# One TensorE visit per attention unit, three units in flight, in the MLP phase of a fused linear-attention, MLP and mixer kernel

### What does this kernel compute?

```python
def _attn_ref(q, k, v, alpha) -> np.ndarray:
    B, H, S, D = q.shape
    state = np.zeros((B, H, D, D), dtype=np.float32)
    y = np.zeros_like(q)
    for t in range(S):
        state = alpha[:, :, t, :, None] * state + np.einsum('bhd,bhe->bhde', k[:, :, t], v[:, :, t])
        y[:, :, t] = np.einsum('bhd,bhde->bhe', q[:, :, t], state)
    return y.astype(np.float32)

def _moe_ref(x, U, V, w_ch1, w_ch2) -> np.ndarray:
    xt = x.transpose(0, 2, 1)
    h = xt @ U @ V
    u = x + h.transpose(0, 2, 1)
    ch = np.maximum(u @ w_ch1, 0.0) @ w_ch2
    return (u + ch).astype(np.float32)
```

### Which lines change?

In the MLP phase each unit's work on TensorE is gathered in one visit. Group k, in every second slot from slot 2, does the first output half of unit k-2, the scores of unit k, the state update of unit k-1 and the second output half of unit k-2; ten groups serve eight units. The waits that stood at the head of each visit stand before the last third of the down projection ahead of it (`group_ready`); two waits stay inside a group. In a PSUM bank fewer matmuls carry the start flag. The three visits of `pe_lr` move from slots 1, 2, 3 to 3, 5, 7 (not for the last batch). ScalarE, VectorE and GpSimd get the order that goes with it; GpSimd's low weight parts are dealt out anew. Four input units are loaded ahead of the first MLP batch in place of two, and the raw copy of U is allocated behind the tiles of the hidden layer.

```diff
@@ -118,11 +118,11 @@
             uL.append(sm(f"uL{h}", [P, DM_TILES, HALF], F32R))
 
         v_raw = u_t[1][:].rearrange("p k n -> p (k n)")[:, 0:SEQ]
-        u_raw = [u_t[1][:, DM_TILES - 1, 0:CPH * 3 * RANK], sm("u_raw", [P, CPH * 3 * RANK])[:]]
-        u_three = [x.rearrange("p (c n) -> p c n", c=CPH) for x in u_raw]
         v_hi = uH[1][:].rearrange("p k n -> p (k n)")[:, 0:SEQ]
         hidH = [sm(f"hidH{i}", [P, HALF], F32R) for i in range(2)]
         hidL = [sm(f"hidL{i}", [P, HALF], F32R) for i in range(2)]
+        u_raw = [u_t[1][:, DM_TILES - 1, 0:CPH * 3 * RANK], sm("u_raw", [P, CPH * 3 * RANK])[:]]
+        u_three = [x.rearrange("p (c n) -> p c n", c=CPH) for x in u_raw]
...
@@ -390,25 +390,28 @@
         def pe_scores(pe, b, u):
             n, s = UNITS * b + u, u % 2
             i, j = score_banks(b, u)
-            pe.wait_ge(S["k_end_done"], n + 1)
-            pe.wait_ge(S["q_rel_done"], n + 1)
-            wait(pe, S["updates_done"], updates_before(b, u - 1) if first_batch(b) and u else updates_before(b, u))
-            if not first_batch(b):
-                wait(pe, S["y_done"], n - 1 if u else n)
-            if u == 0 and not first_batch(b):
-                pe.wait_ge(S["u_done"], 2 * LR_HALF * b)
+            if first_batch(b):
+                pe.wait_ge(S["k_end_done"], n + 1)
+                pe.wait_ge(S["q_rel_done"], n + 1)
+                wait(pe, S["updates_done"], updates_before(b, u - 1) if u else 0)
             for c in range(CPH):
                 for p in range(2):
                     for h, ps in ((0, bank[i]), (1, bank[j])):
                         g = 2 * c + p
                         last = nc.tensor.matmul(ps[side(p), Q_STEP * c:Q_STEP * (c + 1)], k_end[s][rows(h), sub(g)],
-                                                q_slot(u)[rows(h), g, :], start=True, stop=True)
+                                                q_slot(u)[rows(h), g, :], stop=True, skip_group_check=True,
+                                                start=first_batch(b) or c == 0 and (h == 0 or u < 2))
             return last
 
         def act_k_nat(act, b, u):
             n = UNITS * b + u
             act.wait_ge(S["scores_ready"], n + 1)
-            wait(act, S["ds_ready"], n - 1)
+            if first_batch(b):
+                wait(act, S["ds_ready"], n - 1)
+            else:
+                wait(act, S["ds_ready"], n if u else n - 1)
+                if u > 1:
+                    act.wait_ge(S["y_ready"], n - 1)
             nc.scalar.activation(k_nat[u % 2][:], scored_ps(b, u)[:, :, :, 0:HEAD_DIM], ACT.Copy
                                  ).then_inc(S["k_nat_done"], 1)
 
@@ -416,6 +419,8 @@
             n = UNITS * b + u
             dve.wait_ge(S["scores_ready"], n + 1)
             dve.wait_ge(S["k_nat_done"], n + 1)
+            if not first_batch(b) and u:
+                dve.wait_ge(S["updates_done"], updates_before(b, u))
             wait(dve, S["y_ready"], n - 1)
             both = causal[:, None, None, :].to_broadcast([P, 2, CPH, SUB])
             nc.vector.tensor_tensor(probs[u % 2][:], scored_ps(b, u)[:, :, :, HEAD_DIM:], both, ALU.mult
@@ -424,9 +429,10 @@
 
         def pe_state(pe, b, u):
             n, s = UNITS * b + u, u % 2
-            pe.wait_ge(S["k_nat_done"], n + 1)
-            pe.wait_ge(S["mask_done"], n + 1)
-            pe.wait_ge(S[f"v_in{u}"], 16 * (b + 1))
+            if first_batch(b):
+                pe.wait_ge(S["k_nat_done"], n + 1)
+                pe.wait_ge(S["mask_done"], n + 1)
+                pe.wait_ge(S[f"v_in{u}"], 16)
             for c in range(CPH):
                 for p, (i, at) in enumerate(update_places(b, u)):
                     cols = slice(at + HEAD_DIM * c, at + HEAD_DIM * (c + 1))
@@ -436,7 +442,8 @@
                         last = nc.tensor.matmul(bank[i][HEAD_ROW * h:HEAD_ROW * h + wide, cols],
                                                 k_nat[s][side(p), :, :, :].rearrange("p h c n -> p (h c n)")[:, at:at + wide],
                                                 v_sb[u][side(p), c, HEAD_DIM * h:HEAD_DIM * (h + 1)],
-                                                start=True, stop=True)
+                                                stop=True, skip_group_check=True,
+                                                start=first_batch(b) or c == 0 and u == (0 if p else UNITS - 1))
             last.then_inc(S["ds_ready"], 1)
 
         def updates_before(b, u):
@@ -449,6 +456,8 @@
                 nc.scalar.activation(updates[1][0:PAIR_ROWS, :, 1], state[0][0:PAIR_ROWS, :, PLACES - 1], ACT.Copy
                                      ).then_inc(S["updates_done"], 1)
             act.wait_ge(S["ds_ready"], n + 1)
+            if not first_batch(b) and u:
+                act.wait_ge(S["y_ready"], n)
             wait(act, S["st_done"], n - 1)
             place = updates[s][0:PAIR_ROWS, :, 2:PLACES].rearrange("p n (c s) -> p n c s", s=2)
             nc.scalar.activation(place, updates_ps(b, u), ACT.Copy).then_inc(S["updates_done"], 1)
...
@@ -469,8 +478,8 @@
         def pe_output_first(pe, b, u):
             n, s = UNITS * b + u, u % 2
             y0, y1 = (bank[i] for i in y_banks(b))
-            pe.wait_ge(S["st_done"], n + 1)
             if first_batch(b):
+                pe.wait_ge(S["st_done"], n + 1)
                 wait(pe, S["y_done"], n)
             for c in range(CPH):
                 for p in range(2):
@@ -499,19 +509,46 @@
                                             start=False, stop=True, skip_group_check=True)
             last.then_inc(S["y_ready"], 1)
 
-        def pe_settled(pe, b, u):
-            n = UNITS * b + u
-            pe.wait_ge(S["scores_ready"], n + 1)
+        def group_ready(pe, b, k):
+            n = UNITS * b + k
+            if k < UNITS:
+                pe.wait_ge(S["k_end_done"], n + 1)
+                pe.wait_ge(S["q_rel_done"], n + 1)
+            if 0 < k <= UNITS:
+                pe.wait_ge(S["k_nat_done"], n)
+                pe.wait_ge(S["mask_done"], n)
+                pe.wait_ge(S[f"v_in{k - 1}"], 16 * (b + 1))
+            if k > 1:
+                pe.wait_ge(S["st_done"], n - 1)
+                pe.wait_ge(S["updates_done"], updates_before(b, k - 1))
+            if k > 2:
+                pe.wait_ge(S["y_done"], n - 2)
+            if k <= LR_HALF:
+                pe.wait_ge(S["u_done"], 2 * LR_HALF * (b - 1) + LR_HALF + k)
+
+        def banks_left(pe, b, k):
+            n = UNITS * b + k
             pe.wait_ge(S["k_nat_done"], n + 1)
             pe.wait_ge(S["mask_done"], n + 1)
-
-        def half_count(b, u):
-            return UNITS + b if not first_batch(b) else u + 1
-
-        def pe_output(pe, b, u):
-            pe_output_first(pe, b, u).then_inc(S["half_done"], 1)
-            pe.wait_ge(S["half_done"], half_count(b, u))
-            pe_output_second(pe, b, u)
+            if k > 0:
+                pe.wait_ge(S["updates_done"], updates_before(b, k))
+            if k > 1:
+                pe.wait_ge(S["y_done"], n - 1)
+
+        def pe_group(pe, b, k):
+            n = UNITS * b + k
+            if k > 1:
+                pe_output_first(pe, b, k - 2).then_inc(S["half_done"], 1)
+            if k < UNITS:
+                pe_scores(pe, b, k).then_inc(S["scores_ready"], 1)
+            if k > 1:
+                pe.wait_ge(S["half_done"], n - 1)
+            if 0 < k <= UNITS:
+                pe_state(pe, b, k - 1)
+            if 1 < k < UNITS:
+                pe.wait_ge(S["scores_ready"], n + 1)
+            if k > 1:
+                pe_output_second(pe, b, k - 2)
 
...
@@ -531,8 +568,8 @@
 
         def act_output(act, b, u):
             act.wait_ge(S["y_ready"], UNITS * b + u + 1)
-            if not first_batch(b) and u + 1 < UNITS:
-                act.wait_ge(S["ds_ready"], UNITS * b + u + 2)
+            if not first_batch(b) and u + 2 < UNITS:
+                act.wait_ge(S["mask_done"], UNITS * b + u + 3)
             if not first_batch(b):
                 wait(act, S["g_ready"], b)
                 nc.scalar.activation(heads_of(x_natH, u), y_ps(b, u), ACT.Copy).then_inc(S["xnH_done"], 1)
@@ -673,13 +710,15 @@
@@ -673,13 +710,15 @@
                                            hidH[s % 2][:].bitcast(F32), ALU.max, ALU.subtract
                                            ).then_inc(S["hidL_done"], 1)
 
-        def pe_down(pe, b, s):
+        def pe_down(pe, b, s, group=None):
             half, f = s // F_TILES, s % F_TILES
             pe.wait_ge(S["hidL_done"], SLOTS * b + s + 1)
             pe.wait_ge(S["hidH_done"], SLOTS * b + s + 1)
             if first_batch(b) and half == 0:
                 pe.wait_ge(S["partL_done"], part_of(1, f) + 1)
             for m in range(DM_TILES):
+                if group is not None and m == DM_TILES - 1:
+                    group_ready(pe, *group)
                 if f == 0:
                     wait(pe, S["x2_done"], DM_TILES * (2 * b + half) - (DM_TILES - 1 - m) + START)
```

(212 more changed lines are left out.)

### What does the profiler show before the change?

The page is one execution under the profiler, slowest core; times in us unless marked ns, Lnnn a source line. Parts: engine busy times, 40 slices in busy tenths (PEclk is TensorE's granted clock), DMA queues, the critical chain, the costliest instruction groups (busy, mean ns, idle before and its releaser), DMA issues.

```text
span 693.7 us, 15652 instructions
## 1 busy us (share of the span) xinstructions
PE 676.5 (98%) x6360; PEld 645.2 (93%) x6360; DVE 331.5 (48%) x540; ACT 248.5 (36%) x519; POOL 252.2 (36%) x253
## 2 busy tenths in 40 slices
PE   7799999999999999999999999999999999999998
PEld 4478899999999999999999999999999999999998
DVE  8664746425556425556423223485545543544522
ACT  4365433333333333333333333445322432432220
POOL 5465753212233212233211274255431631543121
PEclk9899999999999999999999999999999999999999
DMA  9741705104205104204000624040023004102201
GB/s 267 220 126 47 200 2 155 37 2 126 65 2 155 38 2 123 67 2 113 2 1 35 215 92 137 1 149 24 1 69 114 23 11 152 41 0 68 68 1 69
DMA packets 25353, 52.36 MB, mean 75 GB/s; under 512 B 2144, under 2 KB 18128, under 8 KB 25296
## 3 DMA queue, kind: packets, MB, share of 16 engines
q1 hardware_dynamic: 25296, 51.52, 24.7%
HBM read 42.08 MB, written 9.44 MB: 74 GB/s over the span
## 4 chain that ended last, share of the span: by engine, by line
PE 94%; DVE 3%; issue 2%; ACT 1%; POOL 0%; DVEq 0%; POOLq 0%; ACTq 0%
PE banks L658 23%; PE banks L686 21%; PE banks L1039 20%; PE banks L1111 5%; PE banks L957 5%; PE banks L404 3%; PE banks L482 3%; PE banks L1014 2%; PE banks L1408 2%; PE banks L497 2%; PE banks L436 2%; PE banks L487 2%; DVE state L461 1%; PE banks L606 1%; DVE tokiL L247 1%
## 5 line engine op out<-in xcount | busy, mean ns | idle before, releaser
L672 DVE SCALAR_TENSOR_TENSOR hidL<-banks,hidH 128x384 fp32r<-128x384 f32 x96 | 53.4, 556 | 126.2 <-ACT hidH L668 126.2
L658 PE MATMUL banks<-uH,w1H 128*128 128x384 f32 x288 | 102.4, 356 | 0.3 <-ACT uH L638 0.3
L686 PE MATMUL banks<-hidH,w2H 128*128 128x384 f32 x288 | 98.2, 341 | 0.7 <-DVE hidL L672 0.7
L686 PE MATMUL banks<-hidH,w2L 128*128 128x384 f32 x288 | 97.6, 339 | 0.0
L686 PE MATMUL banks<-hidL,w2H 128*128 128x384 f32 x288 | 97.2, 338 | 0.0
L658 PE MATMUL banks<-uL,w1H 128*128 128x384 f32 x288 | 97.2, 337 | 0.0
L658 PE MATMUL banks<-uH,w1L 128*128 128x384 f32 x288 | 96.9, 337 | 0.0
L668 ACT ACTIVATE hidH<-banks 128x384 fp32r<-128x384 f32 x96 | 47.0, 490 | 105.3 <-PE banks L658 105.3
L370 POOL TENSOR_TENSOR ident_q<-qka_sb,rel 112x384 f32<-112x384 f32 x31 | 29.5, 952 | 87.4 <-DVE rel L354 80.8
L1097 POOL TENSOR_TENSOR u2L<-x_res,u2H 128x384 fp32r<-128x384 f32 x24 | 24.4, 1018 | 95.5 <-ACT u2H L1091 95.5
L658 PEld LDWEIGHTS banks<-uH,w1H 128*128 128x128 f32 x288 | 54.3, 189 | 3.5 <-issue 0.6
(11 more groups left out here) (133 smaller groups left out, 1447.7 us busy)
## 6 DMA issues: line engine op xcount, KB each, us to landing
qka_sb<-qka SPq DMA_DIRECT2D x31, 507.1 KB, 7.1
v_sb<-v_nat SPq DMA_DIRECT2D x32, 144.0 KB, 7.2
stage<-w SPq DMA_DIRECT2D x6, 768.0 KB, 7.8
x_dram<-u_t SPq DMA_DIRECT2D x8, 576.0 KB, 3.7
x_f<-x_dram SPq DMA_DIRECT2D x12, 384.0 KB, 4.2
x_res<-x_dram SPq DMA_DIRECT2D x8, 576.0 KB, 4.3
out_t<-stage SPq DMA_DIRECT2D x24, 192.0 KB, 1.9
stage<-tok_r_t SPq DMA_DIRECT2D x3, 768.0 KB, 4.4
```

What stands on the lines that cost most here:

```text
L658: last = nc.tensor.matmul(ps[:, 0:HALF], w[:, f, P * k:P * (k + 1)], x[half][:, k, :], start=(k == 0 and i == 0), stop=(k == DM_TILES - 1 ...
L672: nc.vector.scalar_tensor_tensor(hidL[s % 2][:], hid_ps[s % 2][:, 0:HALF], 0.0, hidH[s % 2][:].bitcast(F32), ALU.max, ALU.subtract).then_i ...
L686: last = nc.tensor.matmul(acc[m][:, 0:HALF], w[:, f, P * m:P * (m + 1)], x[s % 2][:], start=(f == 0 and i == 0), stop=(f == F_TILES - 1 an ...
```

### What were the times without the change?

| | before |
|---|---|
| time, median of 3 runs | 696.41 us (694.21 to 697.05) |
| the profiled execution's own time, and its span | 695.39 us, 693.7 us |
| busy in the span: TensorE (PE), its weight loads (PEld) | 676.5 us (98%), 645.2 us (93%) |
| VectorE (DVE), ScalarE (ACT), GpSimd (POOL) | 331.5 us, 248.5 us, 252.2 us |
| hidden products (L658), 864 matmuls, busy | 296.5 us |
| down projection (L686), 864 matmuls, busy | 293.0 us |
| PE busy from 0 to 90 us, and from 90 to 385 us | 76.69 us, 294.82 us |

### Faster or slower?

Change in run time: -1.2%.

| | before | after |
|---|---|---|
| median | 696.64 us (694.21 to 697.05, 4 runs) | 687.63 us (686.34 to 689.97, 4 runs) |
| ratio after / before | | 0.9882 (95%: 0.9846 to 0.9917) |
| profiled span | 693.7 us | 686.2 us |
| TensorE busy in it | 676.5 us | 666.6 us |
| start of the first MLP batch in the profiled run | 53.98 us | 54.80 us |

The kernel is 1.2% faster, 8.2 us by the ratio. The length of an MLP batch is taken from the timeline of TensorE, from the first matmul of one batch's hidden products to that of the next (batch 0 from the first one behind its early part, batch 3 to the first matmul of the last hidden products of the phase). These lengths come from one profiled execution of each kernel; in each kernel batches 1 and 2 agree to 0.01 us. Batches 0, 1 and 2, which carry attention units, are each 2.55 to 2.57 us shorter.

A forecast was written before the change was run, and what follows sets the result against it. TensorE, busy 98% of the span, was taken to bound the kernel. The terms 4.2 + 1 + 2.7 - 0.9 = 7.0 us, taken from 696.4 us, gave 689.4 us, between 684.5 and 694 us.

The forecast's parts named there:

- merged visits: MLP batches: seventeen visits become ten, 21 fewer in all, each entry and exit costing some 0.1 us; 4.2 us gained.
- end-of-batch waits: Last two groups of each batch: little or nothing between first output half and its wait; 0.3 us a batch, 0.9 us lost.
- waits moved into the down projection: At the 30 visits that stay, the moved waits should take some of the entry: 1 us gained.
- wait and lowered clock of the first batch: First MLP batch: TensorE's 1.65 us wait for the first unit's scan and 1.0 us of lowered clock go; 2.7 us gained.
- rival of 701 us: GpSimd's weight parts delay keys; TensorE waits 2 us in four groups, then clocks lower: 12 us lost; slower given 0.07.

### Why the prediction came true, and which of its terms were off

The main cause is the one that was forecast: TensorE sets the time, and each visit to the small attention matmuls costs it a fixed piece besides their own length. The change takes 17 visits in a batch down to 10, and the fewer visits give 7.4 us, against a net gain of 8.3 us. Two comparisons show it. With four of the merged visits of each batch cut in two again, work, waits and start flags unchanged, the kernel took 692.0 us in place of 687.6 us, and each batch 1.51 us more, 0.38 us a visit. And with the other two parts taken out (the kernel before with the tiles at their new place, against the changed kernel with the waits back at the head of the visit), a batch went from 103.57 to 101.09 us. Seven visits at 0.38 us, less the one wait of 0.25 us that the change adds at a batch's end, make 2.4 of these 2.48 us, so little is left for the fewer start flags and the moved turns of the MLP's input.

The result, 687.6 us, lies 1.8 us from the forecast 689.4 us. That it lies so near is in part luck: the terms of the sum missed by more than that and cancelled.

The measured parts, by the lengths of the MLP batches in one profiled execution of each kernel:

| part | forecast | measured |
|---|---|---|
| merged visits, with the end-of-batch waits (4.2 - 0.9) | -3.3 us | -7.4 us |
| waits moved into the down projection | -1.0 us | +1.4 us |
| wait and lowered clock of the first batch, less the new waits there | -2.7 us | -0.1 us |
| place of the hidden layer's tiles | none | -2.2 us |
| sum | -7.0 us | -8.3 us (ratio: -8.2 us) |

- **The price of a visit was too low.** The forecast took 0.2 us: the 0.27 us into the small matmuls and the 0.28 us behind the first large one, less the plain 0.175 us each. It left out a third piece, 0.15 us from the start of the last small matmul to the start of the first large one. The batches give the sum: 2.57 us shorter, of which 0.56 us is the place of the tiles; the moved waits cost 0.47 us that the merge must have given first; 2.57 - 0.56 + 0.47 = 2.48 us for 7 visits, 0.35 us each. In this the two waits on TensorE's own completion at the batch's end are included, for which the forecast took off 0.3 us a batch. One of the two was there before, at 0.28 us from start to start as well; without the new one, about 0.25 us, the price is 0.39 us a visit. The Trainium skill, page "TensorEngine Tiling (Array Packing)", section "Key Properties", says that a change of tiling mode, not just of tile, drains TensorE; the traces agree in that the cost lies at the border between large and small matmuls (0.27 us into the small ones, 0.15 us to the first large one and 0.28 us behind it, against 0.17 us plain), though no run here tells a drain from another cause.
- **The moved waits gave nothing and took 0.47 us a batch.** The forecast hoped for 0.03 us at each of 30 entries. With the waits back at the head of the visit the entry stayed at 0.27 us, and the batches went from 101.56 to 101.09 us. A wait ahead of the last third of the down projection asks three large matmuls, about 0.5 us, earlier; at the last visit of the batch, which stands one slot behind the visit before it and not two, TensorE so stands 0.23 us for ScalarE's copy, and the two distances from there on are 0.48 us over the plain ones.
- **The first batch's wait was not removed but exchanged.** The forecast was right that TensorE would no longer stand 1.65 us for the first unit's state scan, with the granted clock at 0.56 to 0.59 for 4 us behind it, and wrong to book that as gain. Three waits of 1.6, 0.3 and 0.9 us came in at the turns of the MLP's input (`pe_lr`) in slots 3, 5 and 7, which now need VectorE's mask or ScalarE's copy of the group just ahead. From start to start, the old wait and the lowered clock cost 3.4 us and the new waits 3.3 us over the plain distances. The clock's part was 1.5 us and not the forecast's 1.0: its 17 large matmuls in 4 us count the ones that overlap the ends of two stretches, and 14 started there. Batch 0 gained 2.55 us, of which 0.45 us is the place of the tiles, so 2.10 us against 2.01 us in batch 1, which had no such wait to lose. Ahead of each of the three new waits a scan on VectorE lies beside GpSimd's weight parts and takes 5.1, 3.7 and 3.8 us (0.96 to 1.65 us for such scans in the second batch), and the mask comes right behind it. For the first it was tried: with GpSimd idle beside it that scan took 1.2 us and the wait at slot 3 was gone, but the weight parts then came late and the kernel took 686.8 us, no less. The forecast's rival named the weight parts, but as work that comes too late; in the changed kernel they come in time and hold up VectorE. No run here removed all of these waits, so what the first batch could still give stays open.
- **A term was missed: the address of a tile.** Allocating the raw copy of U behind the hidden layer's tiles, which so lie 1152 bytes lower, was read as no cost. Alone it took the kernel before from 695.5 to 692.6 us (0.9960, 0.9942 to 0.9979): 864 matmuls that stream those tiles come 176.2 ns apart before and 173.4 ns after. Why the old place is slower was not found.
- **The rival of 701 us did not come.** TensorE waited for no weight part in the changed kernel, and the waits above sum to 2.8 us with the clock at full level, where the rival had 12 us.

### What carries over to other kernels?

Count visits, not only matmuls: in a TensorE stream each change from full-size matmuls to small tiled ones and back cost 0.35 to 0.39 us here, with 24 to 96 small ones in between. Put a wait as late as its data allow when the entry costs the same with it; moving it ahead of independent work can only make it stop sooner. When an order is changed to remove one wait, look for what now stands next behind the same slow engine before booking the gain, and time a change of allocation by itself.

### What did the runs show of the hardware?

- Matmuls of 128x384 from the hidden layer's tiles were 176.2 ns apart at one place in SBUF and 173.4 ns at a place 1152 bytes lower, as the mean over the last MLP batch, while those from tiles that didn't move were 174 ns apart there in both kernels.
- VectorE's scan with two SBUF inputs took 0.96 to 1.65 us early in the second MLP batch (163 to 179 us of the changed kernel) and 3.40 to 5.11 us beside GpSimd's back-to-back subtractions of the first; in two of these it ended 0.83 us after the last of them (67.83 and 68.66 us; 68.67 and 69.50 us). The state scan that had held up TensorE before is another such case, with 5.08 us. Timelines of DVE and of POOL of the kernel before:

```profile
75.70 5.08 DVE L461 TENSOR_TENSOR_SCAN state<-updates,ends 112x384 f32<-112x384 f32 x1 [0.21 <-ACT updates L454]
```

```profile
76.16 0.92 POOL L370 TENSOR_TENSOR ident_q<-qka_sb,rel 112x384 f32<-112x384 f32 x1
77.03 4.55 POOL L230 TENSOR_TENSOR w1L<-stage,w1H 128x384 fp32r<-128x384 f32 x4
...
79.93 1.66 POOL L230 TENSOR_TENSOR w1L<-stage,w1H 128x384 fp32r<-128x384 f32 x1
```

The last line is the fourth of the four by itself. The scan ended at 80.78 us, 0.81 us behind the third (79.97 us), and the fourth took 1.66 us where the other three took 1.0 us: there GpSimd was the one that waited.

- The Trainium skill, page "SBUF — State Buffer", section "SBUF: two separate sides", has VectorE operations with two SBUF inputs and GpSimd operations that read SBUF shut each other out of a port pair: whichever starts first has it for its whole instruction. The traces agree that one holds up the other, and go further: a scan was kept waiting through four instructions of GpSimd in a row, not one. It isn't always the scan that waits: in the kernel before, scans of 1.2 us at 70.72 and 74.29 us ran beside GpSimd operations that took 1.7 and 1.6 us in place of 1.0 and 0.9 us. What decides between the two isn't shown.
- A stop of TensorE didn't by itself bring the lower clock. In the kernel before, ten large matmuls from 82.6 us on, behind the stop of 1.65 us, came 320 ns apart, with the granted clock at 0.56 to 0.59; behind the changed kernel's stop of 1.61 us at 69.21 us the clock stayed at 1.00. What makes the difference isn't shown.
- In the six profiled runs, which share the stand-alone attention part but for the place of a tile and two units' loads, the first MLP batch began between 52.1 and 55.6 us. A difference of under 3 us between single profiled spans can come from that part alone; the lengths of the later batches repeat to 0.02 us.
